# Attention scores by 128-row contractions, and the top-32 search started on two half rows

### Which function is being tuned?

```python
scores = scale * np.matmul(q, k.transpose(0, 1, 3, 2))
kth = np.partition(scores, -32, axis=-1)[..., -32:-31]
scores = np.where(scores >= kth, scores, -1000000000.0)
attn = np.exp(scores - np.max(scores, axis=-1, keepdims=True))
attn = attn / (np.sum(attn, axis=-1, keepdims=True) + 1e-09)
x = np.matmul(attn, v)             # heads side by side: 2304 x 512
h = x @ w_in1;  x = (h - np.tanh(h)) @ w_out1
h = x @ w_in2;  out = np.where(h > 0, h, np.exp(np.minimum(h, 0)) - 1) @ w_out2
```

### What does the change do?

Each key tile now holds the high part of all 576 columns on partitions 0 to 63 and the low part on 64 to 127. A contraction over 128 rows gives high by high plus low by high in one product: a unit has four products of 288 columns on all rows, where it had three pairs on 64 rows. To form the tile, POOL subtracts a helper (zeros above, the high part below) from the raw keys, once for each half. Splits of keys are laid at most one to a slot where possible. The key DMAs bring all 576 columns to both halves of the partitions.

DVE now forms the larger and the smaller of each pair of columns 288 apart, one of them read from PSUM, and searches the first 16 values among the 288 larger ones, the other 16 among all 576. POOL bounds the threshold by the 16th value found first. Attention output is copied into the ring that later holds its low part, and two staging buffers fall away.

```diff
+    KEPT = 3
...
     k_split_slot = {}
-    for n, bh in enumerate(k_order):
-        k_split_slot.setdefault(first_use[bh] - 3, []).append(n)
+    slot = T
+    for n, (b, h) in reversed(list(enumerate(k_order))):
+        freed = last_use[b - 1, h] + 1 if b > 0 else -1
+        slot = max(min(first_use[b, h] - 3, slot - 1), freed)
+        k_split_slot.setdefault(slot, []).insert(0, n)
...
         xt_hi = place("xT_hi", [P, KC, RING * P], F32R)
+        xt_raw = place("xT_raw", [P, KC, RING * P], offset=at[0])
         xt_lo = place("xT_lo", [P, KC, RING * P], F32R)
-        best = place("best", [P, 3, 1 + TOP])
+        best = place("best", [P, 3, 2 + TOP])
...
-        keys_hi, keys_lo, keys_raw = place_split("kT_halves", [P, H, HALF])
+        keys_raw = place("kT_raw", [P, H, S], offset=at[0])
+        keys = place("kT_high_low", [P, H, S], F32R)
+        under = place("zeros_over_kT_high", [P, KEPT, HALF], F32R)
         vals = place("v_rows", [P, FULL + 1, PAIRS, 2 * D])
         q_hi, q_lo, q_raw = place_split("qT_twice", [P, QRING, 2 * P])
         sc = place("scores", [P, SCORES, S])
         wk = place("work", [P, 2, S])
         pt = place("weights_T", [P, 2, FULL + 1, P])
-        tail_raw = place("tail_xT", [P, KC, P])
-        tile_raw = place("tile_xT", [P, KC, P])
...
                 if b > 0:
                     sp.wait_ge(scored, last_use[b - 1, h] + 1)
                 for half in (0, 1):
-                    sp.dma_start(keys_raw[half * D:half * D + D, h, :], kT[b][:, h, half * HALF:(half + 1) * HALF]
-                                 ).then_inc(k_in[h], DMA)
+                    sp.dma_start(keys_raw[half * D:half * D + D, h, :], kT[b][:, h, :]).then_inc(k_in[h], DMA)
...
                     pe.wait_ge(k_in[u.head], 2 * DMA)
-                    products = ((q_raw, keys_raw),)
-                else:
-                    pe.wait_ge(q_split, n - Q_RAW + 1)
-                    pe.wait_ge(k_split, k_split_of[u.batch, 2 * u.pair + 1 if u.tail else u.head] + 1)
-                    products = ((q_hi, keys_hi), (q_hi, keys_lo), (q_lo, keys_hi))
-                after(pe, copied, u.t)
-                parts = ((0, 2 * u.pair), (1, 2 * u.pair + 1)) if u.tail else ((place_, u.head),)
-                terms = [(e, h, l, r) for e, h in parts for l, r in products]
-                for i, (e, h, l, r) in enumerate(terms):
+                    after(pe, copied, u.t)
+                    after(pe, folded, 2 * u.t)
                     for half in (0, 1):
                         rows = slice(half * D, half * D + D)
-                        mm = pe.matmul(ps[:, half, 0:HALF], l[rows, n % QRING, e * P:(e + 1) * P], r[rows, h, :],
+                        mm = pe.matmul(ps[:, half, 0:HALF], q_raw[rows, n % QRING, place_ * P:(place_ + 1) * P],
+                                       keys_raw[rows, u.head, half * HALF:(half + 1) * HALF], start=True, stop=True)
+                    mm.then_inc(scored, 1)
+                    return
+                last = k_split_of[u.batch, 2 * u.pair + 1 if u.tail else u.head]
+                pe.wait_ge(q_split, n - Q_RAW + 1)
+                pe.wait_ge(k_split, 2 * last + 2)
+                pe.wait_ge(copied, u.t)
+                pe.wait_ge(folded, 2 * u.t)
+                parts = ((0, 2 * u.pair), (1, 2 * u.pair + 1)) if u.tail else ((place_, u.head),)
+                terms = [(e, h, q) for e, h in parts for q in (q_hi, q_lo)]
+                for half in (0, 1):
+                    for i, (e, h, q) in enumerate(terms):
+                        mm = pe.matmul(ps[:, half, 0:HALF], q[:, n % QRING, e * P:(e + 1) * P],
+                                       keys[:, h, half * HALF:(half + 1) * HALF],
                                        start=(i == 0), stop=(i == len(terms) - 1))
                 mm.then_inc(scored, 1)
...
             def k_high_part(n):
                 b, h = k_order[n]
                 sc_e.wait_ge(k_in[h], (b + 1) * 2 * DMA)
-                high(keys_hi[:, h, :], keys_raw[:, h, :]).then_inc(k_high, 1)
+                for half in (0, 1):
+                    i = 2 * n + half
+                    after(sc_e, k_split, i - KEPT + 1)
+                    high(under[D:P, i % KEPT, :], keys_raw[D:P, h, half * HALF:(half + 1) * HALF]).then_inc(k_high, 1)
...
             def copy_x(u):
                 e = event_of[u.t]
                 sc_e.wait_ge(attended, e + 1)
+                tile = R + u.batch // 2 if u.tail else u.tile
+                cols = x_columns(tile)
+                if u.pair == 0 and seq_of[tile] >= RING:
+                    sc_e.wait_ge(h_done, (seq_of[tile] - RING) // GN * FC + FC)
                 if u.tail:
-                    half = u.batch % 2
-                    if u.pair == 0 and half == 0 and u.batch > 0:
-                        sc_e.wait_ge(x_split, seq_of[R + u.batch // 2 - 1] + 1)
-                    to = tail_raw[:, u.pair, half * D:(half + 1) * D]
-                    high(to, ps[:, B_OUT, 0:D]).then_inc(x_out, 1)
+                    at_col = cols.start + u.batch % 2 * D
+                    high(xt_raw[:, u.pair, at_col:at_col + D], ps[:, B_OUT, 0:D]).then_inc(x_out, 1)
                 else:
-                    if u.pair == 0 and u.tile > 0:
-                        sc_e.wait_ge(x_split, seq_of[u.tile - 1] + 1)
-                    high(tile_raw[:, u.pair, :], ps[:, B_OUT, 0:P]).then_inc(x_out, 1)
+                    high(xt_raw[:, u.pair, cols], ps[:, B_OUT, 0:P]).then_inc(x_out, 1)
 
             def x_high_part(tile):
                 sc_e.wait_ge(x_out, event_of[last_unit_of[tile]] + 1)
                 after(sc_e, y_saved[seq_of[tile] % RING], seq_of[tile] // RING * DMA)
-                raw = tail_raw if tile >= R else tile_raw
-                high(xt_hi[:, :, x_columns(tile)], raw[:, :, :]).then_inc(x_high, 1)
+                high(xt_hi[:, :, x_columns(tile)], xt_raw[:, :, x_columns(tile)]).then_inc(x_high, 1)
 
...
+            def fold(u, op, half):
+
+                if half == 0:
+                    ve.wait_ge(copied, u.t + 1)
+                nc.vector.scalar_tensor_tensor(out=wk[:, u.t % 2, half * HALF:(half + 1) * HALF], in0=ps[:, 1, 0:HALF],
+                                               scalar=SCALE, in1=sc[:, u.t % SCORES, 0:HALF], op0=ALU.mult, op1=op
+                                               ).then_inc(folded, 1)
+
+            def row(u, n):
+                return wk[:, u.t % 2, 0:HALF] if n < 2 else wk[:, u.t % 2, :]
+
             def top(u, n):
 
-                src = sc[:, u.t % SCORES, :] if n == 0 else wk[:, u.t % 2, :]
                 done = chain if n < 2 else chain_late
                 if n == 0:
-                    ve.wait_ge(copied, u.t + 1)
+                    ve.wait_ge(folded, u.t * 2 + 1)
                     after(ve, biased, u.t - 2)
                 elif n == 1:
                     ve.wait_ge(chain, u.t * 4 + 2)
                 elif n == 2:
                     ve.wait_ge(chain, u.t * 4 + 4)
+                    ve.wait_ge(folded, u.t * 2 + 2)
                 else:
                     ve.wait_ge(chain_late, u.t * 3 + 2)
-                nc.vector.max(best[:, u.t % 3, 1 + n * EIGHT:1 + (n + 1) * EIGHT], src).then_inc(done, 1)
+                nc.vector.max(best[:, u.t % 3, 1 + n * EIGHT:1 + (n + 1) * EIGHT], row(u, n)).then_inc(done, 1)
 
             def drop(u, n):
 
-                src = sc[:, u.t % SCORES, :] if n == 0 else wk[:, u.t % 2, :]
                 if n < 2:
                     ve.wait_ge(chain, u.t * 4 + 2 * n + 1)
                 else:
                     ve.wait_ge(chain_late, u.t * 3 + 1)
-                nc.vector.match_replace(wk[:, u.t % 2, :], best[:, u.t % 3, 1 + n * EIGHT:1 + (n + 1) * EIGHT], src,
+                nc.vector.match_replace(row(u, n), best[:, u.t % 3, 1 + n * EIGHT:1 + (n + 1) * EIGHT], row(u, n),
                                         LOWEST).then_inc(chain if n < 2 else chain_late, 1)
 
...
+            nc.vector.memset(under[0:D, :, :].bitcast(F32), 0.0).then_inc(under_set, 1)
             for s in range(-1, LAST + 1):
                 new, old = unit(s), unit(s - 1)
                 if new:
-                    top(new, 0)
+                    fold(new, ALU.max, 0)
+                    fold(new, ALU.min, 1)
                 if old:
                     top(old, 2)
                 if new:
-                    drop(new, 0)
+                    top(new, 0)
                 if old:
                     drop(old, 2)
                 if new:
-                    top(new, 1)
+                    drop(new, 0)
                 if old:
                     top(old, 3)
                 if new:
+                    top(new, 1)
                     drop(new, 1)
...
             def k_low_part(n):
                 b, h = k_order[n]
-                po.wait_ge(k_high, n + 1)
                 if b == 0 and h < RAW:
                     po.wait_ge(scored, RAW)
```

(23 more changed lines are left out.)

### What does the profiler show before the change?

How to read it: one execution, slowest core, us unless ns; L and a number is a source line. 1 busy time by engine, 2 the same in 40 slices (tenths; PEclk the granted TensorE clock), 3 DMA queues, 4 the chain that set the end, 5 groups by cost and what they waited for, 6 DMA issues and landing times.

```text
span 1187.3 us, 23778 instructions
## 1 busy us (share of the span) xinstructions
PE 1134.3 (96%) x8552; PEld 995.0 (84%) x8552; DVE 846.0 (71%) x1679; ACT 727.7 (61%) x1741; POOL 662.9 (56%) x1085
## 2 busy tenths in 40 slices
PE   4668999999999999999999999999999999999997
PEld 2456999999999999999999999988888888888886
DVE  7999999999999999999999991545422223223121
ACT  4888888888888888888888884444322222222221
POOL 3899778877779777779777773012222222222221
PEclk9766999999999999999999999999999999999999
DMA  5340012001021010121100102530020020010000
GB/s 172 101 135 19 14 46 81 17 16 34 22 75 47 15 33 8 32 66 51 33 15 15 33 1 72 196 125 1 1 72 1 1 72 1 0 54 1 1 36 18
DMA packets 53028, 51.34 MB, mean 43 GB/s; under 512 B 9136, under 2 KB 40368, under 8 KB 52912
## 3 DMA queue, kind: packets, MB, share of 16 engines
q1 hardware_dynamic: 52912, 49.83, 14.1%
HBM read 40.37 MB, written 9.44 MB: 42 GB/s over the span
## 4 chain that ended last, share of the span: by engine, by line
PE 90%; POOL 5%; DVE 2%; issue 1%; ACT 0%; DMA 0%; SPq 0%; POOLq 0%
PE ps L542 19%; PE ps L560 17%; PE ps L577 17%; PE ps L598 17%; PE ps L521 7%; PE ps L495 7%; PE ps L506 5%; POOL w_in_lo L905 2%; POOL w_out_lo L905 1%; PE ps L507 1%; DVE best L820 1%; DVE work L829 1%; POOL bias_and_sums L945 1%; POOL scores L950 1%; POOL qT_twice_lo L919 0%
## 5 line engine op out<-in xcount | busy, mean ns | idle before, releaser
L820 DVE MAX8 best<-work 128x8 f32<-128x576 f32 x432 | 310.7, 747 | 0.1
L1000 POOL TENSOR_TENSOR elu_lo<-elu_h,elu_hi 128x512 fp32r<-128x512 f32 x72 | 92.8, 1289 | 357.9 <-ACT elu_hi L632 357.9
L829 DVE MATCH_REPLACE8 work<-best,work 128x576 f32<-128x576 f32 x288 | 214.1, 743 | 0.0
L885 DVE TENSOR_SCALAR exp_h<-exp_h 128x512 f32<-128x512 f32 x72 | 30.8, 428 | 239.9 <-ACT exp_h L773 239.9
L542 PE MATMUL ps<-xT_hi,w_in_hi 128*128 128x256 f32 x576 | 176.9, 307 | 1.8 <-POOL xT_lo L911 1.8
L560 PE MATMUL ps<-gT_hi,w_out_hi 128*128 128x256 f32 x576 | 172.8, 300 | 0.4 <-DVE gT_lo L841 0.4
L773 ACT ACTIVATE exp_h<-ps 128x512 f32<-128x512 f32 x72 | 43.1, 598 | 199.0 <-PE ps L577 199.0
L542 PE MATMUL ps<-xT_lo,w_in_hi 128*128 128x256 f32 x576 | 163.5, 284 | 0.0
L542 PE MATMUL ps<-xT_hi,w_in_lo 128*128 128x256 f32 x576 | 163.3, 283 | 0.0
L560 PE MATMUL ps<-gT_hi,w_out_lo 128*128 128x256 f32 x576 | 162.2, 282 | 0.0
L560 PE MATMUL ps<-gT_lo,w_out_hi 128*128 128x256 f32 x576 | 161.9, 281 | 0.0
(11 more groups left out here) (75 smaller groups left out, 2934.4 us busy)
## 6 DMA issues: line engine op xcount, KB each, us to landing
qT_twice_raw<-qT SPq DMA_DIRECT2D x128, 64.0 KB, 2.2
w_in_raw<-w_in SPq DMA_DIRECT2D x8, 1024.0 KB, 5.4
w_out_raw<-w_out SPq DMA_DIRECT2D x8, 1024.0 KB, 5.4
kT_halves_raw<-kT SPq DMA_DIRECT2D x64, 72.0 KB, 2.3
ffn_yT<-yT_of_tiles SPq DMA_DIRECT2D x18, 256.0 KB, 2.7
v_rows<-v SPq DMA_DIRECT2D x16, 256.0 KB, 2.9
yT_raw<-ffn_yT SPq DMA_DIRECT2D x4, 1024.0 KB, 5.4
out<-out_rows SPq DMA_DIRECT2D x16, 256.0 KB, 2.5
```

Source lines behind the costliest of these rows:

```text
L820: nc.vector.max(best[:, u.t % 3, 1 + n * EIGHT:1 + (n + 1) * EIGHT], src).then_inc(done, 1)
L829: nc.vector.match_replace(wk[:, u.t % 2, :], best[:, u.t % 3, 1 + n * EIGHT:1 + (n + 1) * EIGHT], src, LOWEST).then_inc(chain if n < 2 els ...
L1000: nc.gpsimd.tensor_tensor(g2_lo[:, f % 2, :], g2[:, f % 2, :], g2_hi[:, f % 2, :], ALU.subtract).then_inc(g2_split, 1)
```

### How long did it take before?

| | |
|---|---|
| time, median of 3 (lowest, highest) | 1189.02 us (1187.31, 1189.31) |
| profiled execution, span | 1187.3 us |
| busy: PE, DVE, ACT, POOL | 1134.3, 846.0, 727.7, 662.9 us |
| DVE busy, 710 to 770 us | 22.88 us: the searches have ended |
| 850 to 1187 us: PE busy, granted clock | 330.93 of 337 us, 1.00 |
| DVE, 128x256 read from PSUM (L836) | 425 ns |
| DVE, MAX8 and MATCH_REPLACE8, 128x576 | 747 and 743 ns |
| POOL, half of a weight block, 128x512 (L905) | 1276 ns, 32 of them from 30 to 120 us |
| POOL, difference and low part of a step (L954, L959) | 741 and 738 ns |

### Faster or slower?

Run time went up by 2.0%.

The changed kernel takes 1212.82 us (median of 4 runs, 1212.58 to 1213.12) against 1189.09 us before: 1.0205 times as long, 95% interval 1.0191 to 1.022. It is 24 us slower, and outside the predicted range.

What follows compares the result with a forecast made beforehand. DVE and PE were taken to bound the steady stretch, POOL and DVE the early one, PE the end. From 1189.09 us, -25 + 10 + 5 = -10 us gave 1179 us, range 1161 to 1194.

Steps and rivals of the forecast that it cites:

- plain slots: Steady slots without a key split: about 99 of 123, each falling by 0.25 us, 25 us gained.
- the slots in which keys are split: 24 steady slots where POOL needs 5.6 us, more than 4.87: perhaps 10 us lost after slack.
- the early ones: Early stretch, POOL already full: 18 units and eight keys cost about 5 us beyond its slack.
- the room for POOL's new work: Slack on POOL in key slots and early stretch, taken off its added work, leaving 10 and 5 us lost.
- the price of the bound: POOL's new threshold instruction in every unit: about 0.22 us plus a wait of 0.1.
- a gain per slot above what PE saved: Steady slots without key splits were to fall by 0.25 us, with PE's saving estimated at 0.2.
- DVE's saving: Search on DVE: four operations shrink, saving 1.16 us; folds cost 0.75, a drop 0.1; net 0.3 us a unit.
- the bare sum over 24 slots: POOL's additions in the 24 steady slots with keys, all exposed, without slack: 19 us.
- The bare sum: POOL's additions in the early stretch, 18 units at 0.3 and eight keys at 0.8, all exposed: 12 us.
- The other way out: POOL's additions all exposed, PE saving only 0.07 us a slot: near 1205 us; slower by over 0.2% had chance 0.2.
- The doubled key transfers: Key DMAs at the start, counted within the about 5 us of early cost; no separate size.
- The rival that fell: Follow-up theory: folds hold the PSUM bank PE wants; search alone would take 1200 us or more; no chance given.

Runs made afterwards that it cites:

- the fastest kernel: Changed kernel with bound and key halves subtracted on DVE, ACT's key copies last in its slot, first four keys wholly on POOL: 1177.44 us, ratio 0.9913.
- the scores alone: Changed kernel with the old search (seven full-row operations, no folds, no bound), new keys and products kept: 1196.9 us, ratio 1.0074.
- both parts on DVE: Changed kernel with the bound and the first half of each key's low part moved from POOL to DVE: 1189.6 us, ratio 1.0013.

### Why was the prediction wrong?

The main cause of the slowdown is work that the change gives to POOL, in slots where POOL then sets the pace: an instruction that bounds the threshold in every unit, and a second subtraction for every key. With the bound moved to DVE and nothing else changed the kernel took 1193.73 us instead of 1212.82, 19 us less. With half of every key subtracted on DVE as well, and ACT's key copies put last in its slot so that this could take effect, it took 1180.77 us, which is faster than before. The forecast was 1179 us, the sum of -25 for plain slots, +10 for the slots in which keys are split and +5 for the early ones; by the trace these three came out at -14.0, +23.7 and +14.1 us. The steps that failed are the room for POOL's new work, counted where there was none, the price of the bound, half of what it cost, and a gain per slot above what PE saved.

**The gain in plain slots was forecast as 25 us and was 14.** The forecast took DVE's saving (0.3 us a unit) and PE's (0.2) and let a slot fall by 0.25. But both engines were full at the same pace, 4.82 us a slot, and then a slot falls by the smaller saving, PE's, not by a figure between the two. With the search alone and its bound on DVE, DVE's busy time from 600 to 700 us fell from 100 to 94.52 us and the plain slots stayed at 4.81 us for 4.83: alone, the search brought nothing. With the new keys and products alone, and the old search, DVE still started a unit every 4.82 us there. DVE's own estimate was good: in the fastest kernel the folds of successive steady units start at 412.89, 417.38 and 421.88 us, 4.49 us apart, bound included, where the seven full-row operations took 4.82. There were also 92 plain slots and not 99, because the slots around the keys lost too. PE's saving is seen in the changed kernel's timeline, with starts in us:

```profile
643.82 0.28 PE L572 MATMUL ps<-gT_lo,w_out_hi 128*128 128x256 f32 x1
643.94 0.29 PE L506 MATMUL ps<-kT_high_low,qT_twice_hi 128*128 128x288 f32 x1
644.07 0.29 PE L506 MATMUL ps<-kT_high_low,qT_twice_lo 128*128 128x288 f32 x1
644.20 0.29 PE L506 MATMUL ps<-kT_high_low,qT_twice_hi 128*128 128x288 f32 x1
644.33 0.30 PE L506 MATMUL ps<-kT_high_low,qT_twice_lo 128*128 128x288 f32 x1
644.46 0.28 PE L554 MATMUL ps<-xT_hi,w_in_hi 128*128 128x256 f32 x1
644.58 0.28 PE L554 MATMUL ps<-xT_hi,w_in_lo 128*128 128x256 f32 x1
```

The four products take 0.52 us (643.94 to 644.46), and from the last product ahead of them to the second behind them it is 0.76 us. Before, the same distance was 1.03 us (400.38 to 401.41): three pairs in 0.59 us and a longer step on either side and inside. That is 0.27 us saved. Every second slot has the 64-column products of attention just ahead of the scores, and there the step in front remains: 0.75 us from the first score product to the second product behind (649.20 to 649.95) against 0.81 (651.43 to 652.24 before), 0.06 saved. The mean of 0.17 us is what two successive slots lost, 9.64 us before (641.79 to 651.43) and 9.30 after (639.90 to 649.20). The Trainium skill, TensorEngine Tiling (Array Packing), under Key Properties, says that changing the tiling mode, not just the tile, drains the engine; the longer steps in this trace, 0.21 to 0.23 us where products otherwise follow at 0.12 to 0.13, agree with it. They do not prove it: behind the transposes there is a step of 0.20 us too (642.43 to 642.63), where the rows show 128*128 on both sides.

**The key slots were forecast to lose 10 us and lost 23.7.** POOL's need in such a slot was put at 5.6 us, from the rows, and the bare sum over 24 slots at 19 us; half of it was then taken off for slack. Next to none was there. With the bound at its measured 0.6 us the need is 5.9 us, and 24 times the excess over 4.87 is 25 us (an estimate from these numbers), close to the 23.7 measured. POOL's idle time that looked like slack is mostly waits for ACT's tanh, 63.9 us from 200 to 700 us before and still 18.8 after, beside the lost time in key slots. POOL works through its list in order, which is the likely reason why it didn't help. The 31 slots around the keys averaged 5.79 us. The keys' share is 11.8 us with the scores changed alone, and the bound's 11.4 (what its removal gave back here).

**The early stretch was forecast to lose 5 us and lost 14.1.** Two things failed. The bare sum was 12 us (18 units at 0.3 and eight keys at 0.8), and 7 of it were taken off for slack. And the bound was priced at about 0.3 us, its length and one wait. Measured, a plain early unit went from 4.3 to 4.9 us, 0.6, for an instruction of 0.26 us. It stands in a row of short instructions: around it the gaps are 0.08 to 0.10 us each where the reciprocal of the sum, the bias and the normalisation overlapped before, and POOL was full. With the bound put between the sum and the reciprocal of another unit, which do not need it, 0.26 us of it came back. Before the change POOL's busy time from 30 to 120 us, 84.15 of 90, looked like room for 6 us; 2.7 us of that were waits for DVE and ACT, the rest such gaps. Without the bound the early loss falls from 14.1 to 4.6 us; the scores alone, with all the key work, lose 3.4.

**What was right.** That POOL takes the gain back, by the two additions named, and that the end beyond the searches does not change (the spans differ by 23.8 us, the units by 23.7). The other way out, all of POOL's additions exposed and PE saving only 0.07 us a slot, was given as 1205 us. It named the mechanism, but its sum was wrong: 12 and 19 us lost and 7 won (99 slots at 0.07) on 1189 make 1213 us, not 1205. That this is the measured 1212.8 is in part luck, since each part was too small, by 2, 5 and 7 us, and the errors cancel. The doubled key transfers did not delay the first units: the first normalisation starts at 19.59 us for 19.52 before.

**The rival that fell.** Folds that hold the PSUM bank until DVE has read it could have stalled PE. With the search alone and its bound on DVE, all folds are there, and the kernel took 1188.49 us, ratio 1.0003 (0.9994 to 1.0012).

What stays open is why POOL's instructions stop overlapping around the bound even where none needs the one ahead of it: the normalisation starts 0.29 us after the bias with the bound on POOL, wherever it stands, and 0.17 with it on DVE (98.35 to 98.52 us in that run's trace). So it isn't the reading of the bounded value; no run goes further.

### What carries over to other kernels?

Before work is moved or added, ask in which slots the receiving engine is full, not how busy it is on average: here POOL was 56% busy before the change and 60% after, and yet set the pace in most of some 50 of the 144 slots. Take no slack off where it can't be placed in the slot itself. Where two engines are both full, a slot falls by the smaller of their savings; relieve each alone to see it. Price a short instruction on a full engine by the distance between its neighbours' starts with and without it, and place it between two that don't depend on it, or on an engine that waits there anyway.

When a loss is spread over parts, relieve them together: ACT's reordering alone was worth 1.4 us and, with POOL relieved, 9 us.

### What did the hardware show that was not expected?

A DVE subtraction of 128x288 with both inputs in SBUF lasted 446 ns at best and 1559 at worst, by its line in the kernel with both parts on DVE:

```profile
L826 DVE TENSOR_TENSOR kT_high_low<-kT_raw,zeros_over_kT_high x32: 448/800/1559, 19.7 to 549.1; 128x288 fp32r<-128x288 f32 x32
```

MAX8, MATCH_REPLACE8 and the folds that read PSUM beside SBUF kept their lengths beside a busy POOL: 443, 443 and 451 ns on average for 288 columns in the changed kernel, the 288 folds between 445 and 460. The Trainium skill, SBUF — State Buffer, under Who interferes with whom, states that a DVE instruction with two SBUF inputs contends with a GpSimd instruction that reads SBUF, and one with at most one SBUF input outside the 2-port modes does not. The trace agrees on both, and shows that either engine can be the one held up. The 1559 ns began beside a POOL subtraction of weights and ended 0.3 us after it. A subtraction of normal length ran beside a POOL normalisation that took 1.08 us, where 0.76 us is its mean; both rows are of the run with half of each key on DVE:

```profile
19.70 1.08 POOL L990 TENSOR_SCALAR scores<-scores,bias_and_sums 128x576 f32<-128x576 f32 x1
```

```profile
19.79 0.45 DVE L826 TENSOR_TENSOR kT_high_low<-kT_raw,zeros_over_kT_high 128x288 fp32r<-128x288 f32 x1
```

So work that goes from POOL to DVE to relieve it is best of the second kind; the bound, on single columns, took 196 ns there.
